# Block 0 of a fused attention and MoE kernel: near and far steps in banks of their own, weight remainders last, block 1's softmax early

### What does this kernel compute?

```python
w = weight_gen - max(weight_gen, axis=-1); w = exp(w); w = w / (sum(w, -1) + 1e-9)   # 8 heads, 7 taps
out[b,s,h,g] = sum_k w[b,s,h,k] * x_pad[b, s+k, h, g]       # x: 2 x 4096 x 192, six zero rows ahead
x1 = (silu(x @ w_gate) * (x @ w_val)) @ w_out               # 192 -> 1536 -> 192
h  = x1 @ w_in                                              # 192 -> 2048
y  = (h * clip(h + 3, 0, 6) / 6) @ w_out2                   # 2048 -> 192
```

### What does the change do?

It touches only what leads up to and through the first tiles of block 0.

- The near steps (0, 1) of block 0's turned input are summed in the first accumulator pair, the far steps (2, 3) in the second, and the tail in the second up pair; before, all main columns were in the first accumulator pair and the tail in the second. Each part is turned, cast and split on its own.
- Tile 1 goes to the first accumulator pair and tile 2 to the second up pair (before, the other way round); tile 4 waits for the product of tile 2, not of tile 1.
- Block 1's tap weights are loaded second, ahead of the input window; their maximum is taken before block 0's convolution, GpSimd subtracts it, and ScalarE takes the exponentials and loads the Silu table before it casts the first weights. The third weight piece is cast ahead of the input.
- GpSimd computes the tap 2 product in two parts, and the far part of the tap 1 product, which was VectorE's.
- In tiles 0 and 1 the products with the weights' remainders come last.

```diff
         def gated_pair(i, n):
             if isinstance(i, int) and i < 2:
-                if n == 2:
+                if n == 2 - (i == 0):
                     return acc_pair[i + 1]
+                if (i, n) == (0, 2):
+                    return up_pair[1]
                 if (i == 0) == (n > 2):
                     return up_pair[(n + 1) % 2]
...
+        def main_part0(part):
+            return acc_pair[1 if part is near else 2][:, :, 0:P].rearrange("p h (b c) -> p h b c", c=P // 2)
+        tail_banks0 = up_pair[1][halves[0], :, 0:STEPS * TAIL]
...
                 sp.dma_start(taps[:, 0:TAPS], ...).then_inc(s_taps0, 16)
+                sp.dma_start(taps[:, TAPS:2 * TAPS], ...).then_inc(s_taps_next, 16)
                 sp.dma_start(window[:, FIRST_ROWS * D:WIN * D], ...).then_inc(s_window0, 16)
...
             for q in range(2):
                 load_piece(q)
-            sp.dma_start(taps[:, TAPS:2 * TAPS], ...).then_inc(s_taps_next, 16)
...
+            pool.wait_ge(s_tap_max, 2)
+            shift_on(nc.gpsimd, HEADS, 2 * HEADS).then_inc(s_shifted, 1)
             pool.wait_ge(s_norm0, 2)
...
-            product0(2, in_turned).then_inc(s_pool_set, 1)
+            for part in (near, far):
+                product0(2, in_turned, part).then_inc(s_pool_set, 1)
+            pool.wait_ge(s_turned0, 2)
+            product0(1, prod_odd, far).then_inc(s_pool_set, 1)
...
             nc.scalar.activation(exps0, heads_all[:, 0:HEADS, :], ACT.Exp).then_inc(s_exp, 1)
-            for q in range(2):
-                weight_hi(q)
-            input0_hi_main()
-            input0_hi_tail(0)
-            weight_hi(2)
-            act.wait_ge(s_lo0_tail, 1)
-            input0_hi_tail(1)
-            weight_hi(3)
             act.wait_ge(s_shifted, 2)
             exponentials(TAPS, 2 * TAPS)
             nc.scalar.activation(warm[:, 1:2], half_col[:, :], ACT.Silu)
+            for q in range(3):
+                weight_hi(q)
+            input0_hi_main()
+            input0_hi_tail()
+            weight_hi(3)
...
             shift_sub(0, HEADS).then_inc(s_shifted, 1)
+            dve.wait_ge(s_taps_next, 16)
+            shift_max(HEADS, 2 * HEADS)
             conv_block0()
-            shift_early1()
             input0_lo_main()
+            dve.wait_ge(s_exp, 2)
+            early_conv_op(1, 0)
             input0_lo_tail()
-            dve.wait_ge(s_exp, 2)
-            for k in range(CONV_OPS - len(conv1_gaps)):
+            for k in range(1, CONV_OPS - len(conv1_gaps)):
                 early_conv_op(1, k)
...
-                elif rotated and n in (3, 4):
+                elif rotated and n in ((3,) if i == 0 else (3, 4)):
                     pe.wait_ge(s_hidden, tiles_by[at - 3])
                 elif at >= 2:
                     pe.wait_ge(s_hidden, tiles_by[at - 2])
...
+                pe.wait_ge(s_in0_half, 1)
+                own_part(0, "hi", near)
+                pe.wait_ge(s_lo0_near, 1)
+                own_part(0, "lo", near)
+                own_part(1, "hi", near)
+                own_part(1, "lo", near)
+                pe.wait_ge(s_in1_hi, 1)
+                own_part(0, "hi", far)
+                own_part(1, "hi", far)
+                pe.wait_ge(s_in1_lo, 1)
+                own_part(0, "lo", far).then_inc(s_own0, 1)
+                own_part(1, "lo", far).then_inc(s_own0, 1)
+                for at in (0, 1):
+                    pe.wait_ge(s_own0, at + 1)
+                    for k in (0, 2):
+                        low_up(at, k)
+                        mm = high_up(at, k)
+                    mm.then_inc(s_crossed0, 1)
+                pe.wait_ge(s_w_lo, 2)
...
+            def first_ups():
+                first_up_tiles()
+                first_up_rest(0)
                 up_begin(2)
-                ups_ahead(1, LAG - 2)
+                first_up_rest(1)
+                up_begin(3)
+                ups_ahead(2, LAG - 3)
```

More of the change, by code:

```diff
@@ L271, in swiglu_hardswish_kernel @@
         s_eps0 = sem("s_eps0")
+        s_in0_far = sem("s_in0_far")
+        s_lo0_near = sem("s_lo0_near")
+        s_own0 = sem("s_own0")
+        s_crossed0 = sem("s_crossed0")
         s_in0_half = sem("s_in0_half")
         s_in0_tail = sem("s_in0_tail")
-        s_lo0_tail = sem("s_lo0_tail")
         s_pool_taps = sem("s_pool_taps")
@@ L332, in main_banks, with main_columns0, part_by_lane @@
         def main_banks(b):
-            return acc_pair[1 if b == 0 else 2][:, :, 0:STEPS * TAIL]
+            assert b > 0
+            return acc_pair[2][:, :, 0:STEPS * TAIL]
         tail_banks = acc_pair[2][halves[0], :, STEPS * TAIL:]
+        def main_part0(part):
+            return acc_pair[1 if part is near else 2][:, :, 0:P].rearrange("p h (b c) -> p h b c", c=P // 2)
+        def main_columns0(half, t):
+            banks = acc_pair[1 if t < near.stop else 2]
+            return banks[:, half, 0:P].rearrange("p (b t q) -> p b t q", t=STEPS // 2, q=SQ)[:, :, t % (STEPS // 2), :]
+        def part_by_lane(ap, part):
+            return ap.rearrange("p (h b c) -> p h b c", h=2, b=2)[:, :, :, part.start * SQ:part.stop * SQ]
+        tail_banks0 = up_pair[1][halves[0], :, 0:STEPS * TAIL]
         def columns_of(banks, half, t):
@@ L430, in load_window0 @@
                 sp.dma_start(taps[:, 0:TAPS], taps_by_p[:, ROTATE * TAPS:(ROTATE + 1) * TAPS]).then_inc(s_taps0, 16)
+                sp.dma_start(taps[:, TAPS:2 * TAPS], taps_by_p[:, (ROTATE + 1) * TAPS:(ROTATE + 2) * TAPS]
+                             ).then_inc(s_taps_next, 16)
                 sp.dma_start(window[:, FIRST_ROWS * D:WIN * D], x_by_p[:, (at - HALO + FIRST_ROWS) * D:(at + STEPS) * D]
@@ L485, in _ @@
                 load_piece(q)
-            sp.dma_start(taps[:, TAPS:2 * TAPS], taps_by_p[:, (ROTATE + 1) * TAPS:(ROTATE + 2) * TAPS]
-                         ).then_inc(s_taps_next, 16)
             for q in range(2, OWN - 1):
@@ L537, in _, with product0 @@
                                     base=0, pattern=[[-1, P]], channel_multiplier=1).then_inc(s_const, 1)
[L539 to L542, removed]
+            def product0(j, dst, part=slice(0, STEPS)):
+                heads = slice(part.start * H, part.stop * H)
+                return nc.gpsimd.tensor_tensor(
+                    dst[:, :].rearrange("p (c g) -> p c g", g=G)[:, heads, :],
+                    window[:, j * D:(j + STEPS) * D].rearrange("p (c g) -> p c g", g=G)[:, heads, :],
+                    pool_taps[:, heads, j:j + 1].to_broadcast([P, heads.stop - heads.start, G]), ALU.mult)
+            pool.wait_ge(s_tap_max, 2)
+            shift_on(nc.gpsimd, HEADS, 2 * HEADS).then_inc(s_shifted, 1)
             pool.wait_ge(s_norm0, 2)
@@ L629, in input0_hi_main, with input0_hi_tail @@
                 act.wait_ge(s_in_main, 1)
-                for half, s in ((0, s_in0_half), (1, s_in1_hi)):
-                    nc.scalar.copy(by_lane(inp[1]["hi"][:, :])[:, half, :], main_banks(0)[:, half, :]).then_inc(s, 1)
-            def input0_hi_tail(half):
+                nc.scalar.copy(part_by_lane(inp[1]["hi"][:, :], near), main_part0(near)).then_inc(s_in0_half, 1)
+                act.wait_ge(s_in0_far, 1)
+                nc.scalar.copy(part_by_lane(inp[1]["hi"][:, :], far), main_part0(far)).then_inc(s_in1_hi, 1)
+            def input0_hi_tail():
                 act.wait_ge(s_in_banks, 1)
-                return nc.scalar.copy(by_lane(inp[1]["tail_hi"][halves[half], :]), tail_banks).then_inc(s_in0_tail, 1)
+                for half in halves:
+                    nc.scalar.copy(by_lane(inp[1]["tail_hi"][half, :]), tail_banks0).then_inc(s_in0_tail, 1)
             def input1_hi_main(b):
@@ L784, in normalise @@
                 return nc.vector.tensor_tensor(w, w, denom[:, :].unsqueeze(2).to_broadcast([P, HEADS, K]), ALU.mult)
[L786 to L794, removed]
             def shift_early2():
@@ L810, in conv_block0 @@
                 dve.wait_ge(s_norm0, 2)
-                zt = taps_in_banks(up_pair[1])
+                zt = up_pair[0][:, 1, 0:TAPS].rearrange("p (a h k) -> p a h k", a=2, k=K)
                 nc.vector.tensor_tensor(zt, exps0.rearrange("p (a h) k -> p a h k", a=2),
@@ L829, in conv_block0 @@
                 dve.wait_ge(s_turned0, 2)
-                for a in range(2):
-                    nc.vector.tensor_tensor(four[:, a], by_step_pair(window[:, D:(1 + STEPS) * D])[:, a],
-                                            zt[:, a, :, 1:2].to_broadcast([P, HEADS // 2, G]), ALU.mult).then_inc(s_set0, 1)
+                nc.vector.tensor_tensor(four[:, 0], by_step_pair(window[:, D:(1 + STEPS) * D])[:, 0],
+                                        zt[:, 0, :, 1:2].to_broadcast([P, HEADS // 2, G]), ALU.mult).then_inc(s_set0, 1)
             def early_conv_op(b, k):
@@ L941, in input0_lo_main @@
             def input0_lo_main():
[L942 to L946, removed]
+                for part, s_hi, s_lo in ((near, s_in0_half, s_lo0_near), (far, s_in1_hi, s_in1_lo)):
```

(117 more changed lines are left out.)

### What did one profiled run look like?

One profiled execution on the slowest core, in us unless ns is written; L12 is line 12 of the kernel. 1 busy time (PEld: TensorE's weight loads), 2 busy tenths in 40 slices (PEclk: granted clock), 3 DMA queues, 4 the chain that ended last, 5 costly groups with the idle time before them and its releaser, 6 DMA issues.

```text
span 1180.1 us, 26125 instructions
## 1 busy us (share of the span) xinstructions
PE 1174.9 (100%) x10389; PEld 1017.4 (86%) x10389; DVE 874.6 (74%) x1337; ACT 635.3 (54%) x1107; POOL 45.3 (4%) x42
## 2 busy tenths in 40 slices
PE   9999999999999999999999999999999999999998
PEld 7899998888888888888888888888888888888987
DVE  8898787868778686786867769677696776865565
ACT  6657456464563645536455463654636546364565
POOL 7340000000000000000000000000000000000000
PEclk9999999999999999999999999999999999999999
DMA  6312030110302102020020300203002030100000
GB/s 216 116 46 62 3 78 1 36 45 5 75 1 51 29 8 73 2 63 17 9 71 1 76 5 12 68 1 79 1 14 65 1 80 1 21 26 3 13 7 21
DMA packets 80129, 44.28 MB, mean 38 GB/s; under 512 B 54693, under 2 KB 70819, under 8 KB 79905
## 3 DMA queue, kind: packets, MB, share of 16 engines
q1 hardware_dynamic: 79888, 42.62, 14.0%
q10 hardware_dynamic: 144, 0.20, 0.0%
HBM read 30.99 MB, written 11.80 MB: 36 GB/s over the span
## 4 chain that ended last, share of the span: by engine, by line
PE 98%; DVE 1%; ACT 0%; DMA 0%; issue 0%; DVEq 0%
PE up_pair L1130 36%; PE acc L1145 25%; PE up_pair L1136 18%; PE acc L1152 16%; PE acc L1441 0%; PE acc L1448 0%; PE acc L1449 0%; PE acc L1442 0%; PE acc L1443 0%; PE acc L1130 0%; PE acc L1136 0%; DMA taps<-in_weight_gen_dram 0%; DVE sum_odd L818 0%; PE acc L1528 0%; ACT L734 0%; DVE prod_odd L818 0%
## 5 line engine op out<-in xcount | busy, mean ns | idle before, releaser
L1130 PE MATMUL up_pair<-in_hi,up_hi 64*128 64x512 f32 x1264 | 347.6, 387 | 0.2 <-DVE hidden L930 0.2
L1130 PE MATMUL up_pair<-in_lo,up_hi 64*128 64x512 f32 x1268 | 347.6, 386 | 0.0
L1130 PE MATMUL up_pair<-in_hi,up_lo 64*128 64x512 f32 x1268 | 347.6, 386 | 0.0
L1152 PE MATMUL acc<-hid_hi,dn_tail 64*128 64x512 f32 x862 | 332.9, 386 | 0.0
L1145 PE MATMUL acc<-hid_lo,dn_hi 64*128 64x512 f32 x862 | 332.9, 386 | 0.0
L1145 PE MATMUL acc<-hid_hi,dn_hi 64*128 64x512 f32 x862 | 332.8, 386 | 0.0
L1145 PE MATMUL acc<-hid_hi,dn_lo 64*128 64x512 f32 x862 | 332.8, 386 | 0.0
L1152 PE MATMUL acc<-hid_lo,dn_tail 64*128 64x512 f32 x862 | 332.8, 386 | 0.0
L938 DVE TENSOR_TENSOR hid_lo<-hidden,hid_hi 128x512 fp32r<-128x512 f32 x439 | 305.8, 697 | 2.3 <-ACT hid_hi L622 1.5
L933 DVE SCALAR_TENSOR_TENSOR hidden<-hidden,up_pair 128x512 f32<-128x512 f32 x250 | 171.6, 687 | 182.9 <-ACT hidden L615 182.6
L615 ACT ACTIVATE hidden<-up_pair,half_col 128x512 f32<-128x512 f32 x250 | 172.0, 688 | 208.3 <-DVE hid_lo L938 146.0
(11 more groups left out here) (176 smaller groups left out, 1437.2 us busy)
## 6 DMA issues: line engine op xcount, KB each, us to landing
window<-in_x_dram SPq DMA_DIRECT2D x24, 288.0 KB
window<-in_x_dram SPq DMA_DIRECT2D x15, 384.0 KB, 4.6
out_dram<-out_rows SPq DMA_DIRECT2D x360, 16.0 KB, 1.5
turned_dram<-in_turned SPq DMA_DIRECT2D x56, 96.0 KB, 3.8
out_main<-turned_dram SPq DMA_DIRECT2D x14, 256.0 KB, 2.9
in_tail<-turned_dram SPq DMA_DIRECT2D x28, 128.0 KB, 3.1
stage<-in_moe_w_out_dram SPq DMA_DIRECT2D x7, 384.0 KB, 3.9
taps<-in_weight_gen_dram SPq DMA_DIRECT2D x1, 1344.0 KB, 6.8
```

The lines of the kernel that those rows point to most:

```text
L1130: return nc.tensor.matmul(dst[:, :], w[lane[half], col:col + P], a[lane[half], :], start=first and product == 0, stop=False)
L1152: return nc.tensor.matmul(acc[y][1], dn_tail[y][lane[half], k, :], a[lane[half], n % RING, :], start=half == HIGH and product == 0 and k == 0,
```

### How long did it take before?

| | |
|---|---|
| time, median of 3 runs | 1182.11 us (1182.07 to 1182.21) |
| the profiled execution's own time | 1181.89 us |
| its span | 1180.1 us |
| TensorE matmul (PE) busy | 1174.9 us (100%) |
| TensorE weight load (PEld) busy | 1017.4 us (86%) |
| VectorE (DVE) busy | 874.6 us (74%) |
| ScalarE (ACT) busy | 635.3 us (54%) |
| GpSimd (POOL) busy | 45.3 us (4%) |
| granted clock of TensorE | 0.999 |
| chain that ended last | PE 98%, DVE 1% |

### What happened to the run time?

The edit hardly moved the run time (+0.14%).

| | before | after |
|---|---|---|
| time, median of 22 runs each | 1182.09 us (1181.97 to 1182.21) | 1183.59 us (1183.43 to 1184.52) |
| ratio, 95% interval | | 1.0014 [1.0008, 1.002] |
| the profiled execution's own time | 1181.89 us | 1183.53 us |
| its span | 1180.1 us | 1181.7 us |
| PE busy | 1174.9 us | 1175.3 us |

What follows compares the result with a forecast made beforehand. TensorE was taken to bound the kernel. Tile 4's wait of 1.6 us less 0.5 us from the earlier chain made 1.1 us slower: 1182.1 + 1.1 = 1183.2 us, range 1182.2 to 1184.2.

Steps and rivals of the forecast that it cites:

- What the wait costs: Tile 4's opening, now behind tile 2's product: 20.35 instead of 18.75 us, 1.6 us later if that product kept its time.
- The way to the other side: Start through tile 2's product: earlier casts, softmax and Silu gain over 1.6 us, tile 4 opens no later; 1181.8 us.
- That TensorE bounds the kernel and nothing behind absorbs the shift: Whole kernel: TensorE busy 1174.9 of 1180.1 us, so a shift of its unbroken run's start reaches the end.
- the gain of the early softmax: Tiles 0 to 2: table loaded before the weights land; tile 3 opens 0.8 us earlier, tile 2's chain 0.5 us earlier.
- The near/far split and the remainders put last: Start of block 0: little more gain, since GpSimd starts its remainders one half product later; no size given.

### Why was the prediction right on the outcome and its cause, and wrong on the gain?

The forecast was 1183.2 us (1182.2 to 1184.2), 1.1 us slower and within 0.2% of before; measured were 1183.59 against 1182.09 us, 1.50 us slower.

**The main cause.** The loss is TensorE's wait at tile 4's opening. With tile 2 in the second up pair, tile 4, which uses that pair next, must wait for tile 2's product, and TensorE comes to it right behind tile 2's last matmul, while Silu and product still have to run. Tile 4 opened at 20.20 us instead of 18.75. Two runs show that this is the cause: the kernel before with only the places of tiles 1 and 2 exchanged took 1183.74 us, all of the loss and a little more; the changed kernel with tile 4's opening put behind the rest of tile 3, so that other matmuls fill the wait, took 1182.77 us. The Trainium skill, "PSUM — Partial Sum Buffer", section "Engine vs sequencer instructions", says that matmuls start and complete in program order. The trace agrees: tile 3's rest, which was free to run (it ran from 18.58 us in the kernel with tile 4's opening put behind it), stood behind the waiting opening until 20.20 + 0.8 = 21.00 us.

**What the wait costs.** It was put at 20.35 - 18.75 = 1.6 us, if tile 2's product kept its time. That was right: with the places alone exchanged tile 4 opened at 20.38. The way to the other side, that the whole chain would come forward by more than 1.6 us, did not occur, and the 1181.8 us that the prediction gave it followed from no sum.

**That TensorE bounds the kernel and nothing behind absorbs the shift** was right: the first down projection came 1.57 us later (the row behind it 1.34 us) and the span grew by 1.6 us.

**The step that failed: the gain of the early softmax.** The prediction had tile 3 open 0.8 us earlier and tile 2's product end 0.5 us earlier, since tile 0's Silu would no longer wait for a table load. Measured were 0.16 and 0.17 us. With 0.17 in the place of 0.5 the sum is 1.6 - 0.17 = 1.43, and with 0.11 us for the first pair behind the wait, which the sum did not have, it is 1.54, near the measured 1.50. Both errors made the forecast too low; the range of 1 us to each side covered them. Four things were overlooked:

- TensorE had only 0.37 us of idle time there to give back. Tile 1's rest would have been followed by the next pair at 16.21 us and was followed at 16.58 (in the kernel before tile 1's last pair issued at 15.98, and 0.23 us is the step of a running stream); an earlier Silu cannot open tile 3 before TensorE comes to it. The 0.8 us were read from ScalarE's row and not held against TensorE's.
- VectorE was as late as ScalarE. In the kernel before with only the softmax moved early, the Silu of tile 0 started 0.60 us earlier and the product behind it 0.06 us later, 15.90 for 15.84, as VectorE was busy with block 1's tap weights until 15.99. The input window also landed later there, and all of TensorE's work with it by 0.24 us. The time did not move (1182.08 us).
- The change also delays tile 0. Its last matmul issued at 14.58 instead of 13.94: two more pairs of tile 1's matmuls (0.45 us) now stand before it, and the short gaps of the stream, such as those of a tenth of a microsecond at 12.29 and 13.56, are about 0.2 us longer in sum. The gaps delay tile 1 too: its last pair issued at 16.17 instead of 15.98. TensorE then opened tile 3 at 16.42 with hardly a wait, so nearly all of the 0.37 us of idle time came back, but 0.19 us of it went into the later stream.
- Between tiles 0 and 2 the chain follows TensorE. The prediction took 0.3 us off the gain because weight casts on ScalarE and convolution work on VectorE lie there. In both kernels tile 2's Silu waited for tile 2's last pair and started 0.45 us behind it (18.98 behind 18.53 before, 18.82 behind 18.37 after), and the product started within 0.04 us of the Silu's end. So it moved by what TensorE had moved at tile 3's opening, 0.16 us.

**The near/far split and the remainders put last** were said to give little: all parts of the change but the places of the tiles together gave about 0.15 us (1183.74 with the places alone, 1183.59 with everything). How they divide among themselves was not measured. One thing hides in that sum. With block 1's taps loaded second the input window lands later, and VectorE's first product started at 5.91 us instead of 5.51; TensorE's first projection of block 0 still issued at 10.94 in both kernels. The stretch between the two was 5.43 us before, 5.43 with only the softmax moved early (5.75 to 11.18), and 5.03 in the changed kernel. So the changes to the start other than the softmax (the near/far split, GpSimd's added half product, the order of the casts) made it 0.40 us shorter together, and the later window took it all.

### What carries over to other kernels?

When a change hands PSUM banks to other tiles, list for each tile whose consumer now has to be done before it opens, and where TensorE stands in its program by then: a wait placed right behind the matmuls that feed the awaited chain costs the whole chain, here Silu, product and semaphores, 1.6 us. In this kernel the gain read from one engine's row was capped by the idle time of the engine that sets the end at that place, and by the other engines of the chain: look at the row of each before adding such a gain to the sum.

### What did the runs show of the hardware?

- A wait of TensorE costs more than its length: the first pair of 64-row, 512-column matmuls behind it took 0.33 to 0.34 us to the next issue instead of 0.23. This was so behind a pause of 0.02 us (16.42, changed kernel), of 0.37 us (16.58, kernel before), of 1.6 us (20.20) and, in a version of the changed kernel in which TensorE finished tile 0 before it went on with tile 1, of 2.7 us (22.80).
- With 1.8 us between two issues (18.37 to 20.20) TensorE stayed at its full clock. In that other version (1187.67 us) there were 2.9 us between them (19.90 to 22.80); within a microsecond of the restart the granted clock went to 0.50, that is 1.2 of 2.4 GHz, and stayed there for about 3 us. The Trainium skill, "TensorE: Matmul & The Clock Gate", section "What's actually happening", has the array at 1.2 GHz when idle. The level agrees; in these rows the clock was still full when the matmuls began again, and fell behind that.
- The same VectorE multiplication by `denom` (128x224) took 0.40 us before, at 15.34, while GpSimd rested, and 1.24 us after, at 14.54, while GpSimd subtracted from 14.22 to 15.52; it ended 0.26 us after GpSimd. The Trainium skill, "SBUF — State Buffer", section "Who interferes with whom", states that a VectorE instruction with two SBUF inputs contends with a GpSimd instruction that reads SBUF. These rows agree. Tile 0's Silu ended at 15.64 and its product started at 15.69, so it held that up little, if at all.
